# Two blocks of TensorE work swapped in each step of an attention stage

## The edit

In `unit` and in the piece behind the loop, `turn_rest` of the pair u-1 is issued ahead of `weigh_full` of the same pair instead of behind it: 14 times in `unit`, once behind the loop. The other call behind the loop, of the last pair itself, stays as it is.

```diff
@@ unit @@
                 scores_full(h, i + 1)
                 if before:
+                    turn_rest(u - 1, 1 - par)
                     weigh_full(h, i - 1)
-                    turn_rest(u - 1, 1 - par)
                 scores_rest(h, i + 1)
                 turn_full(u, par)
                 gather_v(h, i)
@@ behind the loop @@
             product(0, P1)
             product(0, P2)
+            turn_rest(u - 1, 0)
             weigh_full(h, AHEAD - 2)
-            turn_rest(u - 1, 0)
             turn_full(u, 1)
             gather_v(h, AHEAD - 1)
             weigh_rest(h, AHEAD - 2)
```

## What the kernel has to compute

```python
def attention(q, k, v):
    q_d, k_d, v_d = (mean over groups of 4 tokens of q, k, v)
    out_up = repeat(softmax(q_d @ k_d.T / 8) @ v_d, 4)          # pooled branch
    scores = where(abs(i - j) < 4, q @ k.T / 8, -1e9)           # local branch
    return out_up + softmax(scores) @ v

def layer(x, w_gate, w_val, w_out, act):                        # act: sigmoid, then silu
    return (act(x @ w_gate) * (x @ w_val)) @ w_out
```

## Where the time went without the edit

| what | number |
|---|---|
| median of the runs | 967.76 us |
| the profiled execution, its time | 963.21 us |
| its span | 961.4 us |
| TensorE busy with matmuls, share of the span | 99% |
| VectorE, ScalarE, GpSimd busy | 76%, 35%, 32% |
| scores of the full blocks of the third pair start (chain) | 18.20 us |
| the place where the 17th would start, first product instead (chain) | 120.48 us |
| ScalarE idle before the copy of the turned rest (L581), 18 to 134 us, released by PE L975 | 8.8 us |
| VectorE idle before the epsilon (L728), 18 to 134 us | 4.4 us |

### Its profile

One profiled execution on the slowest core, in us unless ns is written; L12 is line 12 of the kernel. 1 busy time (PEld: TensorE's weight loads), 2 busy tenths in 40 slices (PEclk: granted clock), 3 DMA queues, 4 the chain that ended last, 5 costly groups with the idle time before them and its releaser, 6 DMA issues.

```text
span 961.4 us, 16781 instructions
## 1 busy us (share of the span) xinstructions
PE 948.8 (99%) x6206; PEld 913.4 (95%) x6206; DVE 729.9 (76%) x1239; ACT 339.4 (35%) x861; POOL 308.7 (32%) x279
## 2 busy tenths in 40 slices
PE   8999999999999999999999999999999999999998
PEld 5777788999999999999999999999999999999998
DVE  5888867777677677677777788787787887777776
ACT  7999964344221121121222343443221221111111
POOL 6255768998202000003001678884002000000000
PEclk9999999999999999999999999999999999999999
DMA  7567558877886555775554887667855555765552
GB/s 282 187 229 247 206 179 355 316 284 280 328 322 235 214 208 198 270 256 202 206 213 189 312 312 270 267 252 277 340 214 207 213 219 218 255 233 198 197 197 88
DMA packets 44522, 232.60 MB, mean 242 GB/s; under 512 B 4768, under 2 KB 6048, under 8 KB 35232
## 3 DMA queue, kind: packets, MB, share of 16 engines
q1 hardware_dynamic: 44448, 231.63, 64.7%
HBM read 160.83 MB, written 70.78 MB: 241 GB/s over the span
## 4 chain that ended last, share of the span: by engine, by line
PE 88%; ACT 6%; DVE 2%; DMA 2%; POOL 1%; issue 1%; SPq 0%; DVEq 0%; POOLq 0%
PE ps L1094 18%; PE ps L1096 18%; PE ps L1095 18%; PE ps L1103 10%; PE ps L1105 10%; PE ps L1104 10%; ACT p_loc L549 2%; DMA a_kept<-a_mat 1%; ACT p_pool L566 1%; PE ps L922 1%; PE ps L959 1%; PE ps L990 1%; DVE p_loc L737 1%; ACT pt_loc L575 1%; PE ps L916 1%
## 5 line engine op out<-in xcount | busy, mean ns | idle before, releaser
L1094 PE MATMUL ps<-b_mat,a_mat 128*128 128x384 f32 x1008 | 337.7, 335 | 2.9 <-POOL a_mat L461 1.9
L1096 PE MATMUL ps<-b_mat,a_mat 128*128 128x384 f32 x1008 | 336.8, 334 | 0.0
L1095 PE MATMUL ps<-b_mat,a_mat 128*128 128x384 f32 x1008 | 336.7, 334 | 0.0
L682 ACT ACTIVATE ps<-gate 128x768 f32<-128x768 f32 x72 | 58.8, 816 | 400.5 <-DVE gate L863 400.4
L1094 PEld LDWEIGHTS ps<-b_mat,a_mat 128*128 128x128 f32 x1008 | 189.2, 188 | 5.4 <-POOL a_mat L461 2.9
L1103 PE MATMUL ps<-h_mat,o_mat 128*128 128x384 f32 x576 | 192.8, 335 | 0.3 <-DVE h_mat L805 0.2
L1105 PE MATMUL ps<-h_mat,o_mat 128*128 128x384 f32 x576 | 192.4, 334 | 0.0
L1104 PE MATMUL ps<-h_mat,o_mat 128*128 128x384 f32 x576 | 192.4, 334 | 0.0
L1095 PEld LDWEIGHTS ps<-b_mat,a_mat 128*128 128x128 f32 x1008 | 189.2, 188 | 0.0
L1096 PEld LDWEIGHTS ps<-b_mat,a_mat 128*128 128x128 f32 x1008 | 189.2, 188 | 0.0
L821 DVE TENSOR_TENSOR y_sum<-ps,y_sum 128x384 f32<-128x384 f32 x240 | 132.8, 554 | 65.1 <-PE ps L1105 65.1
(11 more groups left out here) (89 smaller groups left out, 1129.5 us busy)
## 6 DMA issues: line engine op xcount, KB each, us to landing
a_mat<-a_kept SPq DMA_DIRECT2D x48, 1792.0 KB, 7.3
a_kept<-a_mat SPq DMA_DIRECT2D x24, 1792.0 KB, 7.7
o_mat<-o_kept SPq DMA_DIRECT2D x48, 512.0 KB, 7.5
a_raw<-in_w_in SPq DMA_DIRECT2D x24, 512.0 KB, 3.8
o_kept<-o_mat SPq DMA_DIRECT2D x24, 512.0 KB, 3.8
qk_in<-in_qk_t SPq DMA_DIRECT2D x16, 576.0 KB, 5.5
x_raw<-activations SPq DMA_DIRECT2D x5, 1536.0 KB, 11.6
o_raw<-in_w_out SPq DMA_DIRECT2D x24, 256.0 KB, 2.9
```

Of the source, the lines that this page charges most:

```text
L682: nc.scalar.activation(both, gate[:], ACT.Sigmoid).then_inc(sig_done, 1)
L1094: nc.tensor.matmul(dst, w[:, 0, :], x[:, 0, :], start=(c == 0), stop=False)
L1095: nc.tensor.matmul(dst, w[:, 0, :], x[:, 1, :], start=False, stop=False)
L1096: last = nc.tensor.matmul(dst, w[:, 1, :], x[:, 0, :], start=False, stop=(c == 1))
```

## Forecast, written ahead of the run

TensorE, in order, nearly fills the time to about 128 us; a longer TensorE-VectorE loop costs 2.4 us, the last pair 0.72 us: about 3 us, partly swallowed, 2.2 us on 967.76 us gives 970.0 us, range 964.0 to 974.0 us.

## On the chip

Slower: a run takes 0.66% more time than it did.

| what | before | after |
|---|---|---|
| median of seven runs | 965.45 us (962.7 to 968.13) | 971.24 us (970.2 to 971.98) |
| ratio, 95% interval | | 1.0066 (1.0048 to 1.0084) |
| profiled execution, its time | 963.21 us | 971.98 us |
| span | 961.4 us | 970.2 us |
| ScalarE waiting for the turned rest, the 14 copies of the loop | 4.1 us | 0 us |

A forecast was written before the change was run, and what follows sets the result against it.

The forecast's parts named there:

- within 1%: Whole kernel: a time within 1% of the kernel before, given a chance of 0.96.
- The loop: TensorE and VectorE, scores through epsilon to next scores: 7.48 us a pair against 7.31, 2.4 us over 14 distances.
- the turning: TensorE's turning of the rest, now ahead of the weighing: 0.72 us of the forecast 7.48 us between pairs.
- The pairs that ScalarE bounds may swallow some of it: Pairs bounded by ScalarE may absorb some of about 3 us in sum, leaving 2.2 us.
- ScalarE's waits for the turned rest: ScalarE gets its turned tiles about 0.95 us sooner, so its 8.8 us of waiting should shrink.
- The last pair loses 0.72 us: Last pair, behind the loop: the epsilon is already on its path, so it loses the whole 0.72 us.
- The sum: Loop and last pair: about 3 us, some maybe swallowed, so 2.2 us on 967.76 us, 0.2%.
- The other side: All 15 places: every pair pays 0.72 us for the later epsilon, 10.8 us, ending at 978.6 us.

## Afterwards

### Why the prediction was right, and what was too small in it

The time, 971.24 us, lies in the range of 964 to 974 us, and within 1% was the likeliest outcome. The cause is the one it named: **the swap puts the weighing of the full blocks 0.85 us later, and with it VectorE's epsilon, which may write its PSUM bank only when the weighing is done; that closes a loop of TensorE and VectorE of 7.55 us a pair, where the pairs had followed each other after 7.30 us on average: 3.7 us over 14 distances.** Shown twice: with the old order and the epsilon made to wait for the second block, the pairs are 7.64 us apart and the kernel takes 972.16 us; with the swapped order and epsilon and reciprocal kept in SBUF, dropping the wait alone takes the mean of four distances from 7.56 to 7.34 us and the kernel from 994.87 to 988.5 us.

The timelines show the same pair by pair. Before, the distances were not alike: five of 7.05 to 7.08 us, six of 7.30 to 7.40 us, three of 7.63 or 7.64 us. Each is, to 0.02 us, 5.64 us plus the time from the end of the full blocks' scores, where the weighing began, to the epsilon. Two pairs of the kernel before:

```profile
54.34 0.70 PE L916 MATMUL ps<-consts_r 116*116 116x488 f32 x2
...
56.00 1.01 PE L990 MATMUL ps<-pt_loc,vw_in 122*64 122x116 f32 x16
...
57.44 0.18 DVE L728 TENSOR_SCALAR ps<-total 116x14 f32<-116x14 f32 x1
...
61.42 0.70 PE L916 MATMUL ps<-consts_r 116*116 116x488 f32 x2
...
63.08 1.01 PE L990 MATMUL ps<-pt_loc,vw_in 122*64 122x116 f32 x16
...
65.07 0.18 DVE L728 TENSOR_SCALAR ps<-total 116x14 f32<-116x14 f32 x1 [0.49 <-ACT p_pool L566]
...
69.05 0.70 PE L916 MATMUL ps<-consts_r 116*116 116x488 f32 x2
```

1.44 us to the epsilon and 7.08 us to the next pair; 1.99 us, with a wait for ScalarE's exponentials, and 7.63 us. In the changed kernel the epsilon comes 0.85 + 1.06 = 1.91 us after the scores (1.97 to 1.99 us in the first three pairs), and the distance is 7.55 us. The mean of that time over the 14 pairs is 1.66 us before and 1.92 us after: the epsilon comes 0.26 us later, and the pairs are 0.26 us further apart.

- *The loop.* Its terms were read off the trace before and added to 7.48 us. Measured are 7.55 us. The term that was off is the turning: 0.72 us to the next block's start before, where the next block began under its end, 0.85 us ahead of the weighing now; the others differ by less than 0.1 us and partly cancel. Small in itself, but the loss is the difference of two near numbers: 0.17 us foreseen, 0.26 us measured, so 2.4 us became 3.7 us.
- *The pairs that ScalarE bounds may swallow some of it.* For this, 0.8 us were held back from the sum. The three slowest pairs, where the epsilon came 1.99 us after the scores in the old order, do lose nothing. But the mean of 7.31 us, against which the loop was set, holds them already, so they were counted twice. ScalarE's waits for the turned rest went as foreseen, in the loop from 4.1 us to none, and gave nothing back, since there the epsilon set the distance.
- *The last pair loses 0.72 us.* With the swap behind the loop alone, that stretch is 39.34 us long instead of 38.74 us: 0.6 us. This term was about right.
- *What was missing.* In the profile of the changed kernel the longer gap of TensorE behind the loop, 1.33 us instead of 0.49 us, is followed by half clock, and that stretch takes 3.0 us more than with the swap behind the loop alone, where the clock stays full after the same gap. The mean granted clock was below 1.0 in 6 of 7 executions of the changed kernel, in 6 of 10 with the swap behind the loop alone, in 2 of 10 with the swap in the loop alone, and in 5 of 19 of the kernel before beside them; these counts include dips elsewhere, as one from 11 to 30 us in a profile of the changed kernel with more products put into that gap. That the gap is the cause is not shown, and neither is the clock's share in the median: the one execution of the changed kernel with a mean clock of 1.0 took 971.56 us, no less than the others.
- *The sum.* The expected loss was 2.2 us; measured are 5.8 us between the medians. It was good luck that the time came out near the forecast: the forecast started from 967.76 us, the median of the first three runs before, where seven give 965.45 us. The size of the loss was wrong by more than half; what was too small is the sum of terms, by 1.3 us in the loop and 0.8 us held back for ScalarE. The loop's 3.7 us and the last pair's 0.6 us make 4.3 us. For the other 1.5 us the half clock is the likely source, in part at least, but that stays open.
- *The other side.* Slower by 10.8 us, if every pair paid the whole 0.72 us, did not come: a pair pays 0.26 us on average, since the epsilon had slack in the old order. In the first of the two pairs above it could have come 1.06 us after the start of the weighing and came after 1.44 us; in the second only after 1.99 us.

The Trainium skill, "PSUM — Partial Sum Buffer", section "PSUM bank collisions raise a hardware error", says that semaphores have to guard PSUM by bank and quadrant and not by address. By that rule the epsilon, in columns that the weighing never touches, has to wait for it all the same; no run here shows what happens without the wait in PSUM.

### What to carry to other kernels

Before two blocks of a software-pipelined loop are swapped, follow what each of them releases, not only what each waits for: the block put back here released nothing on TensorE, but a small VectorE operation that shared its PSUM bank and headed the longest loop. Add the terms of that loop in the new order, with each block's duration as it will stand alone, since 0.1 us in a term can be half of the difference. Look at the single distances of the old order and not only at their mean, and don't allow again for pairs that the mean holds already. And where the order opens a longer gap in TensorE, count the time at half clock behind it as a possible further loss: here it came in one of three profiles with such a gap.

### What the runs showed of the hardware

- TensorE's clock after the same gap is not the same in every execution: 1.33 us of idling with 0.61 us of work in the two us around it was followed by almost 7 us at 1.2 GHz in one profile, and by full clock in another; after 1.31 us of idling in a third, with 0.69 us of work in two, the clock stayed full too.
- Two small operands moved from PSUM to SBUF made the kernel over 20 us slower. VectorE's multiplication by the reciprocals took 1.50 us for two when GpSimd was idle and 2.78 us beside GpSimd's work on SBUF, the epsilon 0.16 and 1.04 us. The Trainium skill, "SBUF — State Buffer", section "SBUF: two separate sides", says that VectorE and GpSimd share a pair of ports, which a GpSimd operation locks for the whole instruction against a VectorE operation that has two inputs in SBUF (if GpSimd's reads SBUF) or runs in a mode with two ports, and the other way round. The long times beside GpSimd agree for the multiplication, whose second input had stood in PSUM. The epsilon has one input only, and no run shows in which mode it ran; but its slow ones end with GpSimd's instruction: of 0.78 us at 59.30 us, where GpSimd's ends at 59.27, and of 0.83 us at 74.10 us, where GpSimd's ends at 74.07.
- A product of plain fp32 with 384 columns shows as two matmuls and takes 0.66 us at full clock (the block behind six of them starts 3.97 us after the first), against 0.17 us from one to the next of the kernel's own fp32r matmuls with 384 columns.
